# The last mixer's first channel product in seven half-size products instead of eight

## The edit

Two chunks make a pair (768 rows), two units make a block (256 hidden columns), and the 512 inner columns are halved, so that in each of 3 * 8 blocks xn @ w_ch1 is a 2 x 2 by 2 x 2 product of parts. It is computed in seven products M1 to M7 (each 2 * 3 matmuls of 384 columns) rather than eight. The sums of parts of xn (T1 to T4) are made once for each pair; sums of weights (S1 to S4) once for each block. The weights now stay in SBUF unsplit, and the high and low parts of each product's weights are made anew for every product, by ScalarE and GpSimd, in a ring of 4; those of w_ch2 likewise for every block (`second_hi`, `second_lo`, 2 * 512 columns). VectorE combines the seven products out of two PSUM banks into the four tiles of the hidden layer with eight sums. The `output` matmuls are cut into 12 pieces of 3 matmuls, and pieces of block i - 1 are put behind the products of block i. The gain g_ln is applied when the transposed rows leave PSUM. The loops over chunks are unrolled. All of the first pair's rows are normalised, transposed, combined and split during the groups u and s and w of the last mixer. New names: `operand_hi`, `operand_lo` (768 columns each) split the parts of xn; `keep_m1` copies M1 to SBUF; `combine_x` makes the T's on GpSimd. The core of the diff:

```diff
+    PAIRS = B * S // (2 * CHUNK)
+    PT = 2 * CT
+    BLOCKS = FU // 2
+    M1, M7, M2, M4, M6, M5, M3 = range(7)
+    A11, A12, A21, A22, S1, S2, S4 = range(7)
+    S3 = A21
+    WEIGHT = {M1: A11, M7: S3, M2: A12, M4: A22, M6: S2, M5: S1, M3: S4}
+    C11, C12, C21, C22 = range(4)
+    C_NTH = {C11: 1, C21: 2, C22: 3, C12: 4}
+    W_SUM, C11_SUM, V_SUM, C21_SUM, U2_SUM, U3_SUM, U4_SUM, C22_SUM, C12_SUM = range(1, 10)
+    SUMS = 9
...
+        B11, B12 = raw_x[:, 0:2, 0:CHUNK], raw_x[:, 0:2, CHUNK:2 * CHUNK]
+        B21, B22 = raw_x[:, 2:4, 0:CHUNK], raw_x[:, 2:4, CHUNK:2 * CHUNK]
+        T1, T2, T3, T4 = raw_t1, B11, B12, B12
+        OPERAND = {M1: B11, M7: T3, M2: B21, M4: T4, M6: T2, M5: T1, M3: B22}
...
+        ORDERS = [[M1, M2, M3, M7, M5, M6, M4]] + [[M1, M7, M2, M4, M6, M5, M3]] * (PAIRS - 1)
+        LN0 = U0
+        LO0 = S0 + 5
+        XT_AT = [U0 + 6, U0 + 7, S0, S0 + 1, S0 + 2, S0 + 3]
...
+        BANK_USES = [(i, j) for i in range(NB) for j in uses(i)]
+        def product_bank(i, j):
+            return h_bank[:, BANK_USES.index((i, j)) % 2, 0:CHUNK if j != TILE else DM]
...
+        PIECES_IN = [2, 2, 2, 2, 2, 2, 0]
+        TAIL = [0, 1, 2, 6, 7, 8, 3, 9, 4, 10, 5, 11]
...
+            sp.wait_ge(grouped, nth(B - 1, 0))
+            load_block(0)
...
+            def combine_weights(b, which):
+                if which == 0:
+                    pool.wait_ge(b_loaded[b], 48)
+                else:
+                    pool.wait_ge(b_comb, 4 * b + which)
+                dst, x, y, op = [(S1, A21, A22, ALU.add), (S3, A11, A21, ALU.subtract),
+                                 (S2, S1, A11, ALU.subtract), (S4, A12, S2, ALU.subtract)][which]
+                pool.tensor_tensor(w1[b][:, dst], w1[b][:, x], w1[b][:, y], op).then_inc(b_comb, 1)
+            def product_lo(n):
+                i, j = n // 7, n % 7
+                pool.wait_ge(wp_hi_done, n + 1)
+                pool.tensor_tensor(wp_lo[:, n % WP], w1[i % BLOCKS][:, WEIGHT[j]], wp_hi[:, n % WP].bitcast(F32),
+                                   ALU.subtract).then_inc(wp_lo_done, 1)
...
+            def product_hi(n):
+                i, j = n // 7, n % 7
+                if n >= WP:
+                    act.wait_ge(m_done, n - WP + 1)
+                if i < BLOCKS and j == 0:
+                    act.wait_ge(b_comb, 4 * (i + 1))
+                act.activation(wp_hi[:, n % WP], w1[i % BLOCKS][:, WEIGHT[j]], ACT.Copy).then_inc(wp_hi_done, 1)
...
+            def keep_m1(i):
+                act.wait_ge(m_done, 7 * i + M1 + 1)
+                if i >= 1:
+                    act.wait_ge(c_summed, SUMS * (i - 1) + U2_SUM)
+                act.activation(m1_buf, product_bank(i, M1), ACT.Copy).then_inc(m1_kept, 1)
+            def hidden_hi(i, c):
+                if i >= 1:
+                    act.wait_ge(p_done, 2 * PT * (i - 1) + pieces_at_end(c))
+                act.wait_ge(c_summed, SUMS * i + {C11: C11_SUM, C21: C21_SUM, C22: C22_SUM, C12: C12_SUM}[c])
+                act.activation(h_hi[:, c], c_raw[c], ACT.Relu).then_inc(h_hi_done, 1)
...
+            def tile_drain(i, bank):
+                m = i % PT
+                dve.wait_ge(xt_made, i + 1)
+                dve.tensor_tensor(raw_x[:, :, P * m:P * (m + 1)], bank.rearrange("p (k n) -> p k n", k=KD),
+                                  g_cols[:, :].unsqueeze(2).to_broadcast([P, KD, P]), ALU.mult
+                                  ).then_inc(xt_drained, 1)
+            def operand_lo(p, at):
+                j = ORDERS[p][at]
+                dve.wait_ge(xn_hi_done, 7 * p + at + 1)
+                dve.tensor_tensor(xn_lo[j], OPERAND[j], xn_hi[j].bitcast(F32), ALU.subtract
                                   ).then_inc(xn_lo_done, 1)
+            def sum_to(dst, i, j, other, needs=None):
+                dve.wait_ge(m_done, 7 * i + j + 1)
+                if needs is not None:
+                    dve.wait_ge(c_summed, SUMS * i + needs)
+                dve.tensor_tensor(dst, product_bank(i, j), other, ALU.add).then_inc(c_summed, 1)
+            def hidden_lo(i, c):
+                dve.wait_ge(h_hi_done, 4 * i + C_NTH[c])
+                dve.scalar_tensor_tensor(h_lo[:, c], c_raw[c], 0.0, h_hi[:, c].bitcast(F32), ALU.max, ALU.subtract
+                                         ).then_inc(h_lo_done, 1)
...
+                    elif j == M7:
+                        dve.wait_ge(m1_kept, i + 1)
+                        sum_to(u3_buf, i, M7, m1_buf)
+                    elif j == M2:
+                        sum_to(c_raw[C11], i, M2, m1_buf)
+                        hidden_lo(i, C11)
+                        if tile_of(i) is not None:
+                            tile_stats(tile_of(i))
+                    elif j == M4:
+                        if tile_through(i) is not None:
+                            tile_drain(tile_through(i), product_bank(i, TILE))
+                        sum_to(v_buf, i, M4, u3_buf, W_SUM)
+                    elif j == M6:
+                        sum_to(c_raw[C21], i, M6, v_buf, V_SUM)
+                        sum_to(u2_buf, i, M6, m1_buf)
+                        sum_to(u3_buf, i, M6, u3_buf)
+                        hidden_lo(i, C21)
+                    elif j == M5:
+                        sum_to(u2_buf, i, M5, u2_buf, U2_SUM)
+                        sum_to(c_raw[C22], i, M5, u3_buf, U3_SUM)
+                        if q == 0 and p >= 1:
+                            for m in range(CT):
+                                add_out(p - 1, m, 6 + m + 1)
+                        hidden_lo(i, C22)
+                        if tile_of(i) is not None:
+                            tile_normalise(tile_of(i))
+                    if next_pair(i) is not None and q == BLOCKS - 1 and j >= 1:
+                        operand_lo(next_pair(i), j - 1)
+            sum_to(c_raw[C12], NB - 1, M3, u2_buf, U4_SUM)
+            hidden_lo(NB - 1, C12)
+            for m in range(PT):
+                add_out(PAIRS - 1, m, TAIL.index(6 + m) + 1)
...
+            def product(i, j):
+                n, p, q = 7 * i + j, i // BLOCKS, i % BLOCKS
+                pe.wait_ge(wp_lo_done, n + 1)
+                if q == 0:
+                    pe.wait_ge(xn_lo_done, 7 * (p + 1) if p == 0 else 7 * p + j + 1)
+                bank_read(pe, i, j)
+                bank = product_bank(i, j)
+                for k in range(2):
+                    last = three(bank, wp_hi[:, n % WP, k, :], wp_lo[:, n % WP, k, :], xn_hi[j][:, k, :],
+                                 xn_lo[j][:, k, :], k == 0, k == 1)
+                last.then_inc(m_done, 1)
+            def piece(i, r):
+                c, m = r // CT, r % CT
+                f, tile = c // 2, m + CT * (c % 2)
+                p, q = i // BLOCKS, i % BLOCKS
+                if m == 0:
+                    pe.wait_ge(h_lo_done, 4 * i + C_NTH[c])
+                    pe.wait_ge(w2_lo_done, 2 * i + f + 1)
+                    if i == 0 and f == 0:
+                        pe.wait_ge(copied, nth_copy(B, 0))
+                if q == 0 and f == 0 and p >= 1:
+                    pe.wait_ge(added, PT * (p - 1) + tile + 1)
+                t = slice(P * m, P * (m + 1))
+                three(acc_bank[:, tile, :], h_hi[:, c, t], h_lo[:, c, t], w2_hi[:, f], w2_lo[:, f],
+                      q == 0 and f == 0, q == BLOCKS - 1 and f == 1).then_inc(p_done, 1)
...
+            for i in range(NB):
+                r = 0
+                for j in range(7):
+                    if j == M4 and tile_through(i) is not None:
+                        bank_read(pe, i, TILE)
+                        transpose_xn(tile_through(i), product_bank(i, TILE))
+                    product(i, j)
+                    if i >= 1:
+                        for _ in range(PIECES_IN[j]):
+                            piece(i - 1, r)
+                            r += 1
+            for r in TAIL:
+                piece(NB - 1, r)
```

More of the change, by code:

```diff
@@ L144, in transformer_block @@
[L144 to L150, removed]
+        WP = 4
+        raw_x = place("raw_x", KD * 2 * CHUNK, F32, 0).rearrange("p (k n) -> p k n", k=KD)
@@ new lines, in transformer_block @@
+        wp_hi, wp_lo = wp_r[:, :, 0], wp_r[:, :, 1]
+        w2_r = place("w2_r", 4 * DM, F32R).rearrange("p (s a n) -> p s a n", s=2, a=2)
+        w2_hi, w2_lo = w2_r[:, :, 0], w2_r[:, :, 1]
+        SUMS_AT = at[0]
+        assert SUMS_AT + 2 * DM <= MIXER
+        sums = place("sums", 8 * CHUNK).rearrange("p (s n) -> p s n", s=8)
+        m1_buf, v_buf, u2_buf, u3_buf = sums[:, 0], sums[:, 1], sums[:, 2], sums[:, 3]
+        c_raw = {C11: sums[:, 4], C21: sums[:, 5], C22: sums[:, 6], C12: sums[:, 7]}
@@ new lines, in transformer_block @@
+        h_r = place("h_r", 4 * 2 * CHUNK, F32R).rearrange("p (c a n) -> p c a n", c=4, a=2)
+        h_hi, h_lo = h_r[:, :, 0], h_r[:, :, 1]
+        for j in (M6, M4):
+            operands[j] = place(f"operand{j}", 4 * CHUNK, F32R).rearrange("p (a k n) -> p a k n", a=2, k=2)
```

(134 more changed lines are left out.)

346 lines of the change are left out of this document (189 added, 157 removed).

## The program it belongs to

```python
def _moe2_ref(x, g_ln, w_ch1, w_ch2) -> np.ndarray:
    mu = np.mean(x, axis=-1, keepdims=True)
    var = np.mean((x - mu) ** 2, axis=-1, keepdims=True)
    xn = (x - mu) / np.sqrt(var + 1e-06) * g_ln
    ch = np.maximum(xn @ w_ch1, 0.0) @ w_ch2
    return (x + ch).astype(np.float32)
```

## Where the time went without the edit

| | before |
|---|---|
| median of 3 runs | 817.94 us (817.84 to 818.54) |
| the profiled execution | 820.35 us, span 818.6 us |
| TensorE busy | 806.7 us, 99% of the span |
| VectorE / ScalarE / GpSimd busy | 348.0 / 301.2 / 204.4 us |
| mean granted TensorE clock | 0.998 |
| TensorE busy from 450 to 800 us | 350.00 of 350 us |
| VectorE busy from 600 to 800 us | 45.09 of 200 us |

### Its profile

One profiled execution on the slowest core, in us unless ns is written; L12 is line 12 of the kernel. 1 busy time (PEld: TensorE's weight loads), 2 busy tenths in 40 slices (PEclk: granted clock), 3 DMA queues, 4 the chain that ended last, 5 costly groups with the idle time before them and its releaser, 6 DMA issues.

```text
span 818.6 us, 13760 instructions
## 1 busy us (share of the span) xinstructions
PE 806.7 (99%) x5232; PEld 697.6 (85%) x5232; DVE 348.0 (43%) x773; ACT 301.2 (37%) x759; POOL 204.4 (25%) x296
## 2 busy tenths in 40 slices
PE   8999999999999999999999999999999999999998
PEld 6767888778887788889899999999989999999997
DVE  6876746375553845355753132231321313213111
ACT  5995675455554566345541111111111111111110
POOL 4885656332452434215520000000000000000000
PEclk9999999999999999999999999999999999999999
DMA  6453332311223210153530030030002003002001
GB/s 225 144 171 94 107 99 74 125 43 60 74 69 113 59 60 2 39 193 108 177 129 1 1 116 1 1 105 10 0 25 90 0 0 115 0 0 77 1 1 39
DMA packets 37750, 56.21 MB, mean 69 GB/s; under 512 B 2752, under 2 KB 20160, under 8 KB 37696
## 3 DMA queue, kind: packets, MB, share of 16 engines
q1 hardware_dynamic: 37696, 55.49, 20.6%
HBM read 46.04 MB, written 9.44 MB: 68 GB/s over the span
## 4 chain that ended last, share of the span: by engine, by line
PE 84%; DVE 6%; ACT 4%; issue 3%; POOL 1%; ACTq 0%; POOLq 0%; DVEq 0%
PE psum L1129 23%; PE psum L1131 23%; PE psum L1130 23%; PE psum L1050 5%; PE psum L1095 4%; ACT probs L649 3%; DVE neg_max L851 2%; PE psum L1110 2%; PE psum L1115 2%; PE psum L1212 1%; DVE mix_buf L926 1%; POOL unit_raw L612 1%; PE psum L1181 1%; DVE vn_r L895 0%; DVE row_sum L859 0%
## 5 line engine op out<-in xcount | busy, mean ns | idle before, releaser
L1021 DVE SCALAR_TENSOR_TENSOR h_r<-psum,h_r 128x384 fp32r<-128x384 f32 x96 | 53.5, 557 | 287.2 <-ACT h_r L814 287.2
L814 ACT ACTIVATE h_r<-psum 128x384 fp32r<-128x384 f32 x96 | 47.2, 492 | 340.5 <-PE psum L1131 340.5
L1129 PE MATMUL psum<-xn_r,units_r 128*128 128x384 f32 x384 | 129.6, 337 | 0.0
L1131 PE MATMUL psum<-xn_r,units_r 128*128 128x384 f32 x384 | 129.4, 337 | 0.0
L1130 PE MATMUL psum<-xn_r,units_r 128*128 128x384 f32 x384 | 128.9, 336 | 0.0
L545 POOL TENSOR_SCALAR probs<-probs,row_inv 128x512 f32<-128x512 f32 (+4 forms) x160 | 93.0, 597 | 110.6 <-DVE row_inv L864 110.6
L1131 PE MATMUL psum<-units_r,h_r 128*128 128x512 f32 x288 | 113.7, 395 | 0.0
L1130 PE MATMUL psum<-units_r,h_r 128*128 128x512 f32 x288 | 113.5, 394 | 0.0
L1129 PE MATMUL psum<-units_r,h_r 128*128 128x512 f32 x288 | 111.9, 389 | 0.0
L649 ACT ACTIVATE probs<-psum,neg_max 128x512 f32<-128x512 f32 (+4 forms) x160 | 90.0, 567 | 46.9 <-DVE neg_max L851 44.7
L851 DVE TENSOR_REDUCE neg_max<-psum 128x1 f32<-128x512 f32 (+4 forms) x160 | 80.7, 538 | 60.9 <-PE psum L1050 59.7
(11 more groups left out here) (107 smaller groups left out, 1407.9 us busy)
## 6 DMA issues: line engine op xcount, KB each, us to landing
qk_raw<-qk SPq DMA_DIRECT2D x32, 576.0 KB, 4.0
unit_raw<-w_ch SPq DMA_DIRECT2D x32, 256.0 KB, 3.2
y_norm<-y_scratch SPq DMA_DIRECT2D x6, 768.0 KB, 6.3
y_res<-y_scratch SPq DMA_DIRECT2D x6, 768.0 KB, 4.6
out<-y_res SPq DMA_DIRECT2D x18, 256.0 KB, 2.1
v_raw<-vN SPq DMA_DIRECT2D x16, 256.0 KB, 2.8
y_scratch<-mix_buf SPq DMA_DIRECT2D x16, 256.0 KB, 2.0
w_raw<-w_in SPq DMA_DIRECT2D x8, 256.0 KB, 4.6
```

The costliest lines, as they stand in the source:

```text
L814: act.activation(h_hi[:, f % HR, :], h_bank[:, f % 2, 0:CHUNK], ACT.Relu).then_inc(h_hi_done, 1)
L1021: dve.scalar_tensor_tensor(h_lo[:, f % HR, :], h_bank[:, f % 2, 0:CHUNK], 0.0, h_hi[:, f % HR, :].bitcast(F32), ALU.max, ALU.subtract).the ...
L1129: pe.matmul(dst, a_hi, b_hi, start=start, stop=False)
L1131: return pe.matmul(dst, a_lo, b_hi, start=False, stop=stop)
```

## Measured

Change in run time: -1.4%.

| | before | after |
|---|---|---|
| median | 817.93 us (817.84 to 818.54, 4 runs) | 806.59 us (805.51 to 808.05, 4 runs) |
| ratio | | 0.9861, 95% interval 0.9841 to 0.9880 |
| the profiled execution | 820.35 us, span 818.6 us | 808.05 us, span 806.3 us |
| TensorE busy | 806.7 us | 785.2 us |
| VectorE / ScalarE / GpSimd busy | 348.0 / 301.2 / 204.4 us | 481.6 / 385.1 / 437.9 us |

The time lies in the stated range, 7.1 us above the value named.

A forecast was written before the change was run, and what follows sets the result against it. TensorE alone was taken to bound the channel block. 817.9 - 25.5 (matmuls) - 1.3 (end) + 4 (first block) + 3 (seams) + 1 (mixer) = 799.1; stated as 799.5 us, range 794 to 809.

The forecast's parts named there:

- the stated range: Whole kernel: predicted time between 794 and 809 us.
- the value named: Whole kernel: predicted time of 799.5 us, from a sum of 799.1.
- The bound: Channel block: TensorE alone binds, never idling; 144 fewer matmuls of 384 columns at 0.177 us give 25.5 us.
- The rival that was named: Channel block: two banks turn over late, 0.2 us at each of 168 products, 34 us, about 826 us; slower 0.06.
- The first block: First channel block: 7.4 us of TensorE against about 8 of VectorE and over 9 of GpSimd, 4 us of waiting.
- The seams: Last block of a pair: splitting next x, 7 * 1.1 us, fills VectorE; 1 to 2 us lost at each of two.
- two counts: VectorE in each block: 8 sums and 4 low parts, about 12 * 0.56 = 6.7 us, plus row work.
- the forecast's sum for GpSimd: GpSimd per block: nine subtractions at 0.7 to 1.2 us, some 8 us; four sums more in the first pair.
- The mixer and the end: Last mixer: work on x replaces splitting ten units, 1 us lost; end: three final sums become one, 1.3 us gained.
- the row of 1.98 us: End of kernel: profile row of the three final sums, 1.98 us, expected to shrink to one.

The follow-up runs named there:

- a version without the large waits: Changed kernel with the seven subtractions of the next pair's x spread over two blocks, all work kept: 799.40 us, ratio 0.9767.

## Afterwards

### Why the gain came, and why it was 11 us and not 18

**The main cause.** The change takes 144 of 1152 matmuls of 384 columns away from an engine that never idled, at a spacing of 0.174 us: 25.1 us. Compare with a second profile of the kernel before (the first had a stretch at a lower clock in its attention part, which the change does not touch). TensorE's time in the channel block, from the start of the first product to that of the last matmul, fell from 407.3 us (405.32 to 812.65) to 396.8 us (405.80 to 802.56), by 10.6; the part ahead of it is 0.5 us longer, the end behind it as long as before. Together that is the 10.0 us between the two spans; the medians differ by 11.3. Twelve transposes (1.2 us at 0.102 each) moved out of the block into the mixer, so 26.3 us were to be had in it and 15.7 were lost: 9.8 us in seven waits, up to 5.1 us of half clock behind them, and the start after each wait, about 0.25 us, 1.7 in sum. (These come to 16.6, because the 5.1 is an upper bound.) Most of the loss is at the two seams between the pairs.

**The bound was read rightly.** The forecast was that TensorE alone bound the block and that the matmuls taken away would give back their full spacing, 25.5 us. With an eighth product put back into every block, on a version without the large waits, the kernel took 820.8 us against 799.4. A steady product and its two pieces take 2.43 us, exactly the matmuls' spacing. The rival that was named, a hold-up of 0.2 us at every product, did not come: in a steady block there is no wait at all.

**The first block: right in size, partly by luck.** 4 us of waiting were forecast, because there are no `output` pieces between its products. It cost 2.0 us of waits, 0.5 for starting again and up to 1.7 of half clock. The forecast had nothing for the last two, and the clock did not always fall there: in the trace of another version a wait of 1.74 us at the same place passed at the full clock.

**The seams: the step that failed.** The forecast had VectorE's order in the last block of a pair as full but just in time: seven subtractions of 1.1 us (the low parts of the next pair's x) on top of its usual work, and 1 to 2 us lost at each of two seams, 3 in all. They cost 7.7 us of waits and up to 3.4 us of half clock. Three things were mis-sized. First the subtraction: 0.95 us with GpSimd idle, 1.47 us on the mean and up to 2.42 us in the block, because GpSimd works on SBUF at the same time. With GpSimd's splitting of the weights cut to 8 columns, and nothing taken from VectorE, the kernel took 797.0 us and those waits fell to 1.2 us; with the splitting of x cut instead, 796.8 us. So neither the number of operations nor the stretching does it alone: both together push the sums that free the two banks behind the products. This agrees with what the Trainium skill states on the page "SBUF — State Buffer" in the section "Who interferes with whom": a VectorE instruction with two inputs in SBUF contends with a GpSimd instruction that reads SBUF, and one with at most one, outside the two-port modes, does not. Here the sums with one input in PSUM stayed at 552 ns with and without GpSimd's work.

Second, the total of the work was taken, not the place of each operation. VectorE was busy for only 12.3 of the 15.7 us of a pair's last block, but the work stood late in its order, and three of the seven subtractions fell behind the block's end, among the sums that free the banks. The same subtractions spread over the lighter places of two blocks, nothing left out, gave 799.4 us, 7.2 less.

Third, two counts were low. VectorE has nine sums for each block where the forecast counted eight, and a low part takes 671 ns, not 560: 7.65 us rather than 6.7. And GpSimd's sums of x for the next pair, three of which fall into a pair's last block at 1.85 us each and more, were not in the forecast's sum for GpSimd; it was busy for 14.6 of the 15.7 us there.

**The clock was not in the sum.** The forecast counted a wait as its own length and put the clock at nothing. After a wait of 1.73 us in the first block, after two of 1.86 and 2.35 us at one seam and after one of 1.86 us at the other, the granted clock was at its lower level, 1.2 instead of 2.4 GHz, and matmuls of 512 columns were 0.43 us apart instead of 0.23 (539.05 to 539.48 us in its timeline). In the versions whose waits at the seams were 2.6 us or less in sum it stayed up there. The waits alone do not fix it: with the subtractions spread, a wait of 1.74 us in the first block passed at a granted clock of 1.00, and the spread of 805.5 to 808.1 us between executions of the changed kernel goes with clocks of 0.996 and 0.994. What else decides it stays open.

**The mixer and the end.** 1 us of loss in the mixer was forecast; the part ahead of the channel block is 0.5 us longer although it took in 1.2 us of transposes. At the end 1.3 us were forecast, for three final additions turned into one. They did not come: the row of 1.98 us was read as time behind the matmuls, but it is three additions that had begun before the last matmul started. From the start of the last matmul to the end of the span it is 3.65 us before and 3.70 after.

**What is left.** The fastest version that computes everything took 797.1 us: subtractions spread, the second block's weight sums of GpSimd made ahead, bank-freeing sums first in the first block. VectorE's order in the first block alone changed nothing (806.6 us); the waits there moved. The fastest version still has 2.7 us of waits for VectorE's sums.

### What to carry to other kernels

Where matmuls are traded for element-wise work, the sum over a stage tells whether it fits, but the stalls come where one more task falls on an engine that frees buffers in fixed order, even if that engine is not full: write out for that block which operation frees which bank, with everything that stands ahead of it. And read a group of several instructions at the end of a chain against the timeline: a part of it may run beside the matmuls. Cost an operation with both inputs in SBUF by what it takes while GpSimd works, not by its shortest row. Put optional work (splitting the next inputs) into the light places on both sides of a seam rather than one piece behind each product of the last block.

### What the runs showed of the hardware

- A VectorE subtraction of 128 x 768 took 0.95 us beside an idle GpSimd and up to 2.42 us beside a busy one, and a tensor_scalar of 128 x 512 from SBUF to SBUF 1012 ns on the mean against 541 ns once GpSimd's work was small; sums with one input in PSUM did not change (552 ns for 384 columns).
- fp32 matmuls of 64 columns on 64 rows, 0.26 us each, kept TensorE busy by the profile for 6.2 us at a stretch, and yet the granted clock fell (0.88 from 529 to 536 us, 0.50 from 536 to 540).
- Each wait of TensorE cost some 0.25 us more than the length that the profile gives it: at the first seam the matmuls on both sides of a wait of 1.86 us start 2.20 us apart (529.51 and 531.71), where 0.17 is usual, and the next one 0.25 us later (531.96), again instead of 0.17.
